# One block for the global scores of eight heads, eight value tiles a head, and an earlier mask for a pair's second head

## The edit

- Keys of all four pairs are loaded before the global scores of a batch, and the global queries of all eight heads are multiplied in one block: sixteen products on alternating row halves and column groups of the array, into four PSUM banks. It stands ahead of the first scores of local unit 5. The second quad's rows are in another order (`j ^ qd`).
- VectorE reduces both quads one after the other (`global_maxima`), with two `scg` and `gmx` buffers.
- For units 1, 3, 6 and 8 VectorE masks unit k+5 first and normalises unit k behind it.
- Eight value tiles of 128 keys a head, not nine: the last 32 keys are read from the odd tiles' last one, in rows 64 to 95, so the global probabilities are transposed as 96 columns.
- The order of loads follows.

```diff
+    GR = P // 2 + SG
-        vv = [place("vv0", [P, 4, 9, D + 1], F32)]
+        vv = [place("vv0", [P, 4, 8, D + 1], F32)]
-        ve = [v[:, :, 0:5] for v in vv]
-        vo = [v[:, :, 5:9] for v in vv]
+        ve = [v[:, :, 0:4] for v in vv]
+        vo = [v[:, :, 4:8] for v in vv]
-        scg = place("scg", [P, SL + SG], F32)
+        scg = [place(f"scg{n}", [P, SL + SG], F32) for n in range(2)]
...
         def scores_ps(k):
-            return 0 if k in GQ else 2 * head_of(k)[1]
+            return 2 * (k // 5) if k in GQ else 2 * head_of(k)[1]
+        def rank(k):
+            return k if k < 5 else 5 if k == 9 else k + 1
+        def global_rows(qd, j):
+            return 32 * (j ^ qd)
...
-        SCORES_AT = {(u - AHEAD) % U: u for u in (0, 2, 4, 5, 7, 9)}
+        SCORES_AT = {(u - AHEAD) % U: u for u in (0, 2, 4, 5, 7)}
...
-                sp.wait_ge(scores_ready, U * (i - 1) + GQ[pr // 2] + 1)
-                sp.dma_start(kT[pr][:], k_t[i - 1, pr]).then_inc(qk_loaded[pr], 16)
+                sp.wait_ge(scores_ready, U * (i - 1) + (6, 6, 8, 10)[pr])
+                sp.dma_start(kT[pr][:], k_t[i - 1, pr]).then_inc(qk_loaded[pr] if pr < 2 else global_loaded, 16)
...
             global_queries(1)
+            keys(1, 2)
+            keys(1, 3)
             sp.wait_ge(zeros_ready, 2)
             values(1, 0)
-            keys(1, 2)
             queries(1, 2)
-            keys(1, 3)
...
                 queries(i + 1, 1)
+                global_queries(i + 1)
+                keys(i + 1, 2)
+                queries(i + 1, 2)
                 load_w1(sp, i - 1, w1_loaded, w1s[i - 1][:])
-                keys(i + 1, 2)
                 keys(i + 1, 3)
-                global_queries(i + 1)
+                queries(i + 1, 3)
                 values(i + 1, 0)
-                queries(i + 1, 2)
-                queries(i + 1, 3)
...
                 if k in GQ:
-                    pe.wait_ge(qg_loaded, 16 * i)
-                    pe.wait_ge(masked_ready, U * i + k - 1)
+                    pe.wait_ge(global_loaded, 48 * i)
                 else:
-                    pe.wait_ge(qk_loaded[head_of(k)[0]], 32 * i)
-                    pe.wait_ge(masked_ready, U * i + k)
+                    pair = head_of(k)[0]
+                    pe.wait_ge(*((qk_loaded[pair], 32 * i) if pair < 2 else (q_loaded[pair], 16 * i)))
+                pe.wait_ge(masked_ready, U * i + rank(k))
...
-                    for part in range(2):
+                    def one(qd, j, part):
+                        pr = 2 * qd + j // 2
+                        r = slice(64 * (j % 2), 64 * (j % 2) + 64)
+                        own = kT[pr][r, 0:768].rearrange("r (b n) -> r b n", n=96)[:, :, 0:64]
+                        keys = kT[pr][r, 768:768 + SG] if part else own
+                        at = global_rows(qd, j)
+                        o = ps[at:at + 32, scores_ps(GQ[qd]) + part, 0:SG if part else 512]
+                        return pe.matmul(o, qgT[r, pr, :], keys, start=True, stop=True)
+                    for j in range(4):
+                        for qd in range(2):
+                            one(qd, j, 0)
+                    for qd in range(2):
                         for j in range(4):
-                            pr = 2 * (k // 5) + j // 2
-                            ...
-                    mm.then_inc(scores_ready, 1)
+                            mm = one(qd, j, 1)
+                        mm.then_inc(scores_ready, 1)
...
-                    for c in range(5):
-                        if c == 4:
+                    for c in (0, 4, 1, 2, 3):
+                        if c == 3:
                             waits()
                         for j in range(4):
+                            r = slice(GR - SG, GR) if c == 4 else slice(0, P)
+                            v = vo[qd][r, j ^ qd, 3, :] if c == 4 else ve[qd][:, j ^ qd, c, :]
...
+            def global_maxima(i):
+                for qd in range(2):
+                    k = GQ[qd]
+                    dve.wait_ge(scores_ready, U * i + rank(k) + 1)
+                    dve.wait_ge(probsT_ready, U * (i - 1) + k + 1)
+                    dve.sem_inc(passed_by_dve, 1)
+                    nc.vector.tensor_tensor_reduce(
+                        scg[qd][:], cols(scores_ps(k), SL + SG), cst[:, C_ZERO:C_ZERO + 1].broadcast_to([P, SL + SG]),
+                        1.0, -3.0e38, ALU.add, ALU.max, gmx[qd][:, 0:1]).then_inc(masked_ready, 1)
+                for qd in range(2):
+                    dve.wait_ge(masked_ready, U * i + rank(GQ[qd]) + 1)
+                    nc.vector.tensor_scalar(gmx[qd][:, 1:2], gmx[qd][:, 0:1], -SCALE, None, ALU.mult).then_inc(gmax_ready, 1)
...
-                    normalise(i, k)
-                    if k + 5 < U:
+                    if k not in (1, 3, 6, 8):
+                        normalise(i, k)
+                    if k + 5 < U - 1:
                         maxima(i, k + 5)
-                    elif not last:
+                    elif k == U - 1 and not last:
+                        global_maxima(i + 1)
+                    elif k + 5 >= U and not last:
                         maxima(i + 1, k + 5 - U)
+                    if k in (1, 3, 6, 8):
+                        normalise(i, k)
```

More of the change, by code:

```diff
@@ L110, in program @@
         qgT = place("qgT", [P, 4, SG], F32)
-        vv = [place("vv0", [P, 4, 9, D + 1], F32)]
+        vv = [place("vv0", [P, 4, 8, D + 1], F32)]
         vg = [place("vg0", [P, 4, 4, D + 1], F32)]
         early = at[0]
-        vv.append(place("vv1", [P, 4, 9, D + 1], F32))
+        vv.append(place("vv1", [P, 4, 8, D + 1], F32))
         vg.append(place("vg1", [P, 4, 4, D + 1], F32))
-        ve = [v[:, :, 0:5] for v in vv]
-        vo = [v[:, :, 5:9] for v in vv]
+        ve = [v[:, :, 0:4] for v in vv]
+        vo = [v[:, :, 4:8] for v in vv]
         sc = [place(f"sc{n}", [P, 640], F32) for n in range(2)]
@@ L120, in program @@
         eT = [place(f"eT{n}", [P, 640], F32) for n in range(2)]
-        scg = place("scg", [P, SL + SG], F32)
+        scg = [place(f"scg{n}", [P, SL + SG], F32) for n in range(2)]
         mx = [place(f"mx{n}", [P, 4], F32) for n in range(2)]
-        gmx = place("gmx", [P, 2], F32)
+        gmx = [place(f"gmx{n}", [P, 2], F32) for n in range(2)]
         den = place("den", [P, 4], F32)
@@ L247, in program @@
         zeros_ready, memsets_done, rowmax_ready, c_repeated = (sem(n) for n in ("zeros_ready", "memsets_done", "rowmax_ready", "c_repeated"))
-        qg_loaded = sem("qg_loaded")
-        qk_loaded = [sem(f"qk_loaded{n}") for n in range(4)]
+        global_loaded = sem("global_loaded")
+        qk_loaded = [sem(f"qk_loaded{n}") for n in range(2)]
+        q_loaded = {n: sem(f"q_loaded{n}") for n in (2, 3)}
         v_loaded = [sem(f"v_loaded{n}") for n in range(2)]
@@ L297, in probs_of @@
         def probs_of(k):
-            return scg if k in GQ else pr[k % 2]
+            return scg[k // 5] if k in GQ else pr[k % 2]
         def lowered(i, k):
@@ L324, in keys @@
             def keys(i, pr):
-                sp.wait_ge(scores_ready, U * (i - 1) + GQ[pr // 2] + 1)
-                sp.dma_start(kT[pr][:], k_t[i - 1, pr]).then_inc(qk_loaded[pr], 16)
+                sp.wait_ge(scores_ready, U * (i - 1) + (6, 6, 8, 10)[pr])
+                sp.dma_start(kT[pr][:], k_t[i - 1, pr]).then_inc(qk_loaded[pr] if pr < 2 else global_loaded, 16)
             def queries(i, pr):
-                sp.wait_ge(scores_ready, U * (i - 1) + (2, 4, 7, 9)[pr])
-                sp.dma_start(qT[pr][:], q_t[i - 1, pr]).then_inc(qk_loaded[pr], 16)
+                sp.wait_ge(scores_ready, U * (i - 1) + (2, 4, 8, 10)[pr])
+                sp.dma_start(qT[pr][:], q_t[i - 1, pr]).then_inc(qk_loaded[pr] if pr < 2 else q_loaded[pr], 16)
             def global_queries(i):
-                sp.wait_ge(scores_ready, U * i)
-                sp.dma_start(qgT[:], qg_t[i - 1]).then_inc(qg_loaded, 16)
+                sp.wait_ge(scores_ready, U * (i - 1) + 6)
+                sp.dma_start(qgT[:], qg_t[i - 1]).then_inc(global_loaded, 16)
             def values(i, qd):
@@ L365, in spread_global @@
                     sp.dma_start(x[SG * b:SG * b + SG, NT - 1, D * h:D * h + D],
-                                 xg[qd][32 * j:32 * j + 32, :]).then_inc(xg_spread[qd], 16)
+                                 xg[qd][global_rows(qd, j):global_rows(qd, j) + 32, :]).then_inc(xg_spread[qd], 16)
             for qd in range(2):
@@ L530, in scores @@
             def scores(k):
-                bank = scores_ps(k)
                 if k in GQ:
-                    for part in range(2):
-                        for j in range(4):
-                            pr = 2 * (k // 5) + j // 2
[L537 to L541, removed]
-                    mm.then_inc(scores_ready, 1)
+                    def one(qd, j, part):
[10 more added lines that the diff above has]
+                    for qd in range(2):
+                        for j in range(4):
```

(53 more changed lines are left out.)

## The computation

```python
k_all = concatenate([k_g, k_l]); v_all = concatenate([v_g, v_l])
out_g = softmax(scale * q_g @ k_all.T) @ v_all            # 32 global queries see all 544 keys
s_ll = where(abs(i - j) <= 32, scale * q_l @ k_l.T, -1e9)
out_l = softmax([scale * q_l @ k_g.T, s_ll]) @ v_all      # local queries: global keys and a band
x = softmax-dispatch mixture of 8 experts(attention output)
out = (h - tanh(h)) @ w_out, with h = x @ w_in
```

## Where the time went without the edit

| | |
|---|---|
| median of 3 runs | 318.64 us (318.07 to 319.13) |
| profiled execution | 318.87 us, span 317.1 us |
| TensorE, VectorE, ScalarE, GpSimd busy | 97%, 67%, 44%, 20% |
| granted TensorE clock | 0.999 |
| global scores, L541 | 128 matmul records, mean 396 ns |
| loads of values, L341 | 8 of 1170.0 KB, 7.7 us to landing |
| attention | from the start to about 112 us |

### Its profile

How to read it: one execution, slowest core, us unless ns; L and a number is a source line. 1 busy time by engine, 2 the same in 40 slices (tenths; PEclk the granted TensorE clock), 3 DMA queues, 4 the chain that set the end, 5 groups by cost and what they waited for, 6 DMA issues and landing times.

```text
span 317.1 us, 7840 instructions
## 1 busy us (share of the span) xinstructions
PE 306.9 (97%) x2987; PEld 220.3 (69%) x2987; DVE 211.9 (67%) x443; ACT 139.0 (44%) x293; POOL 64.8 (20%) x62
## 2 busy tenths in 40 slices
PE   7999999999999999999998999999999999999994
PEld 4576777777777786233335888788888888888883
DVE  3887988888889556721258877566556666566572
ACT  1366766666566642111137554432334222532531
POOL 0543434434335001000008964000000000000000
PEclk9999999999999999999999999999999999999999
DMA  7999999999999969999999000030003000300202
GB/s 236 376 375 341 334 377 407 370 401 372 375 390 343 391 232 378 414 407 412 415 419 406 21 2 0 1 132 2 0 0 134 0 0 0 135 1 0 99 2 74
DMA packets 18032, 69.56 MB, mean 219 GB/s; under 512 B 4176, under 2 KB 5840, under 8 KB 14288
## 3 DMA queue, kind: packets, MB, share of 16 engines
q1 hardware_dynamic: 18000, 69.14, 57.7%
HBM read 64.41 MB, written 4.46 MB: 217 GB/s over the span
## 4 chain that ended last, share of the span: by engine, by line
PE 86%; DVE 7%; issue 5%; ACT 1%; POOL 1%; DVEq 0%; POOLq 0%
PE ps L846 20%; PE ps L849 20%; PE ps L550 6%; PE ps L595 5%; PE ps L821 5%; PE ps L746 4%; PE ps L777 4%; PE ps L587 3%; PE ps L566 3%; DVE sc L1101 3%; PE ps L606 2%; PE ps L541 2%; PE ps L560 2%; PE ps L581 2%; PE ps L658 1%
## 5 line engine op out<-in xcount | busy, mean ns | idle before, releaser
L849 PE MATMUL ps<-wlo,gg 128*128 128x512 f32 x204 | 80.5, 395 | 0.0
L846 PE MATMUL ps<-whi,gg 128*128 128x512 f32 x204 | 80.3, 394 | 0.0
L1307 DVE SCALAR_TENSOR_TENSOR nt<-uu,ps 128x512 f32<-128x512 f32 (+2 forms) x80 | 48.4, 607 | 47.3 <-ACT uu L1008 47.1
L1008 ACT ACTIVATE uu<-ps 128x512 f32<-128x512 f32 (+2 forms) x80 | 42.8, 537 | 84.0 <-PE ps L821 78.2
L457 POOL TENSOR_TENSOR sc<-sc,mx 128x640 f32<-128x640 f32 x32 | 40.1, 1253 | 53.5 <-DVE mx L1106 53.5
L1318 DVE TENSOR_TENSOR gg<-nt,ps 128x512 fp32r<-128x512 f32 (+2 forms) x80 | 47.9, 601 | 0.1
L846 PEld LDWEIGHTS ps<-whi,gg 128*128 128x128 f32 x204 | 38.4, 188 | 8.8
L849 PEld LDWEIGHTS ps<-wlo,gg 128*128 128x128 f32 x204 | 38.4, 188 | 8.0
L1101 DVE TENSOR_TENSOR sc<-ps,cst 128x640 f32<-128x640 f32 x32 | 26.2, 820 | 7.5 <-PE ps L550 5.9
L821 PE MATMUL ps<-cT,Pst 128*128 128x512 f32 (+2 forms) x80 | 28.9, 361 | 0.7 <-DVE Pst L1289 0.6
L595 PEld LDWEIGHTS ps<-vv,eT 128*64 128x64 f32 x512 | 18.7, 137 | 13.4 <-issue 11.0
(11 more groups left out here) (130 smaller groups left out, 384.6 us busy)
## 6 DMA issues: line engine op xcount, KB each, us to landing
w<-moe_w SPq DMA_DIRECT2D x11, 2048.0 KB, 11.2
vv<-v_t SPq DMA_DIRECT2D x8, 1170.0 KB, 7.7
w<-moe_w SPq DMA_DIRECT2D x14, 512.0 KB, 11.6
kT<-k_t SPq DMA_DIRECT2D x16, 416.0 KB, 6.3
out<-oo SPq DMA_DIRECT2D x17, 256.0 KB, 2.2
qT<-q_t SPq DMA_DIRECT2D x16, 256.0 KB, 7.3
win<-moe_w_in SPq DMA_DIRECT2D x4, 1024.0 KB, 16.6
wout<-moe_w_out SPq DMA_DIRECT2D x3, 1024.0 KB, 22.2
```

The lines of the kernel that those rows point to most:

```text
L846: pe.matmul(o, g, hi, start=(c == 0), stop=False)
L849: mm = pe.matmul(o, g, lo, start=False, stop=(c == NC - 1))
L1008: nc.scalar.activation(uu[c % 2][:, 0:width], cols(h_bank(i, c), width), ACT.Square, scale=(1.0 / 3) ** 0.5).then_inc(square_ready, 1)
L1307: nc.vector.scalar_tensor_tensor(out=nt[c % 2][:, 0:width], in0=uu[c % 2][:, 0:width], scalar=1.0, in1=cols(h_bank(i, c), width), op0=ALU. ...
```

## Forecast, written ahead of the run

TensorE was taken as almost never idle, partly waiting for VectorE's masks, with VectorE nearly full and DMA full. Terms: 3.6 + 2.3 - 0.8 - 1.3 = 3.8 us less, so 314.9 us, range 312.9 to 317.9.

## Timing with the edit

Run time went up by 0.83%.

The changed kernel took 321.75 us (321.36 to 322.63, 6 runs) beside 318.81 us of the kernel before in the same runs: ratio 1.0083, 95% interval 1.0067 to 1.0099. It is 0.8% slower, where 1.2% faster was forecast.

A forecast was written before the change was run, and what follows sets the result against it.

The forecast's parts named there:

- The two savings that I counted: In the attention stage: merging the two global score blocks, 3.6 us, and masking ahead of normalisation, 2.3 us.
- general allowance of 1.3 us: Over the whole kernel: 1.3 us taken off the savings because VectorE and the DMA engines are nearly full.
- Two reductions behind the block: Between global block and next scores: two VectorE reductions of 0.72 us give back perhaps 0.2 us a batch, 0.8 us in the sum.
- One block in place of two: Global scores on TensorE: 1.3 us for one block in place of 2.2, saving 0.9 us a batch, 3.6 us in four.
- The earlier mask: On VectorE: mask ahead of the 0.86 us normalisation covers a 0.36 us TensorE stall about twice a batch, saving 2.3 us.
- The smaller value tiles: Loads: value tiles shrink by a ninth, about 1 MB of DMA, which should just let the loads keep pace.
- The rival I named: Eight passes overlap only four abreast; early keys behind full DMA queues stall TensorE once a batch: 320 us; slower: chance 0.07.
- sixteen products: A unit's value products on TensorE: 0.69 us where nothing holds them, 1.05 us ahead of a scores block.
- the six long passes: On TensorE: six in a row took 2.84 us, about 0.45 us each, so a block's eight already run about four abreast.

## Review

### Why the prediction was wrong

I forecast 314.9 us, and it came out at 321.75 us. The two savings that I counted are both real. What failed is the step from them to the sum: masking ahead of normalising was priced as a gain alone, with no term for the unit whose normalisation comes late by it, and the start of the kernel had no term at all. A general allowance of 1.3 us for the nearly full VectorE and DMA was all that stood against such waits.

- **The main cause, not in the sum: the normalisation of unit 3 now comes behind a mask that nobody needs yet.** The removal of the global scores from the step between (2.46 to 1.69 us) brings unit 5 forward, and its value products need the PSUM bank that unit 3's normalisation frees. TensorE idled up to 0.6 us there in each batch, and the step took 3.86 us. With that one unit normalised first again, all the rest of the change in place, the step took 3.00 us and the kernel 317.95 us: the ratio to the kernel before went from 1.0083 to 0.9977, 3.4 us. In the traces 3.0 us of the difference lie in the loop and 1.0 us in the clock at the start, so the order's own share is about 3 us, the size of the whole loss of 2.9 us.
- **The way in, not in the sum, and of like size in the trace.** From the first transposes of the attention to the third, 8.6 us passed in place of 5.5 us. The merged block writes four banks, so it waited 1.91 us for the mask of the fourth head where the small one waited 0.24 us; behind the pause the granted clock was 0.66 from 15 to 20 us, which made up 1.3 us of the 3.1 us. With filler products in the pause the clock stayed at 1.00 and the kernel took 321.03 us, a ratio of 1.0069; with other work in the pause it took 320.98 us, a ratio of 1.0058. In both traces the loop passes the gain at the start on to its end. The part that is not the clock, 1.8 us, was read from the traces and taken away by no run.
- **Two reductions behind the block, 0.8 us forecast: mis-sized.** The step behind the block grew from 3.06 to 3.77 us, 0.7 us a batch, 2.1 us in all. The reductions start only when VectorE has normalised units 8 and 9, 0.8 us after the scores were there.
- **One block in place of two, 3.6 us forecast: right.** The block of eight heads took 1.15 us where that of four took 1.12 us, so TensorE had 1.1 us less work in a batch, about 4 us in four; 3.1 us of it showed in the steps that lost a block, the rest went to the longer value products. The Trainium skill, page "TensorE: Matmul & The Clock Gate", section on packing small matmuls, says that products on different tiles of the array run concurrently. The trace agrees: sixteen passes of 512 columns lie within 1.15 us, where six full-size ones in a row took 2.84 us.
- **The earlier mask, 2.3 us forecast: right in itself.** The two steps whose scores wait for a pair's second mask fell from 3.36 to 3.00 us, seven times, 2.5 us. Two runs of the new block, with the new order in units 1, 6 and 8 and without it, differ by 0.7%, 2.4 us. It did not carry over by itself: in the kernel before, the new order of all four units alone (318.51 us, ratio 0.9974, not clear of noise) shortened these two steps by 0.36 us each and lengthened two others by 0.35 us each.
- **The smaller value tiles, counted for the DMA only: no gain seen.** The value products of a global unit grew from 0.79 to 1.06 us with the 32-row tile among them. With the nine tiles alone put back, TensorE's steps got 0.24 us a batch shorter, and as much longer where it waits for VectorE: 321.70 us, ratio 1.0095. The DMA, which I had named as a limit, shows up in no wait of TensorE; from 45 to 60 us its share was 0.94, and 0.90 with the nine tiles.
- **The rival I named (four abreast only, and keys late) did not happen.** What made the kernel slower was neither.

Three readings in the forecast were off without deciding anything: the "sixteen products" of a unit are eight, with two records each, VectorE was busy for 21.4 of 24.9 us of a batch, not for 22.6 of 24.8 us, and the six long passes took 0.47 us each, not 0.45 us.

In the balance of the changed kernel's trace: 2.4 us lost by 20 us (3.1 us on the way in, with a start 0.7 us earlier); in the loop 3.1 us saved in the steps without the second scores block (the longer value products taken off) and 2.5 us by the earlier masks, against 2.5 us for unit 5, 2.1 us behind the merged block and 0.9 us in the global unit before it. That is the difference of the last starts, 2.3 us.

Open stays why the 32-row tile makes the group longer, and in what share of executions the clock falls behind the pause.

### What to carry to other kernels

When a block of work leaves one place of a software pipeline, list everything that the units behind it wait for: they come forward by its length, and what was hidden (here one normalisation) becomes the wait. Reorder two jobs of a nearly full engine only where the consumer of the first is waiting and that of the second is not: in three units the new order brought 2.4 us, and in the fourth it cost about 3 us. And cost the prologue separately, with its own waits: a loop without slack hands what is lost there on to the end (1.1 us and 0.7 us won at the start were both still there in the last step).

### What the runs showed of the hardware that I had not expected

- Eight fp32 products of 64 rows by 32 columns of the array with 512 columns each, and eight with 32 (32 records), on eight different places of the array took 1.15 us together; half as many took 1.12 us.
- After a pause of TensorE of 1.8 to 1.9 us, the granted clock fell to the lower of its levels for part of the next 5 us in two profiled executions (0.66 on average from 15 to 20 us; three transposes took 0.85 us for 0.49 us), and stayed at 1.00 in two others with the same pause. Where it fell, the 1.15 us block right behind the pause was not yet slowed.
- A group of value products in which one tile of five has 32 rows rather than 128 took 1.06 us; with full tiles it took 0.79 us, in the kernel before and with the nine tiles put back.
